# Two-step signalling of the up weights' low parts, and the last batch's logits with the gate's weights stationary, in an attention, MoE and FFN kernel

**Trace summary.** The page is one execution under the profiler, slowest core; times in us unless marked ns, Lnnn a source line. Parts: engine busy times, 40 slices in busy tenths (PEclk is TensorE's granted clock), DMA queues, the critical chain, the costliest instruction groups (busy, mean ns, idle before and its releaser), DMA issues.

```text
span 2041.2 us, 36256 instructions
## 1 busy us (share of the span) xinstructions
PE 2025.9 (99%) x12403; PEld 1809.6 (89%) x12403; DVE 1194.3 (59%) x2726; ACT 633.4 (31%) x1756; POOL 1168.9 (57%) x1451
## 2 busy tenths in 40 slices
PE   8999999999999999999999999999999999999999
PEld 6788999999999999989989999989999989998998
DVE  8876766555554555566554555554555567667666
ACT  8972232222222222232222222222222243334332
POOL 3425555555556656576555556655555576667551
PEclk9999999999999999999999999999999999999999
DMA  5311111111111111105211111111111115111211
GB/s 172 126 66 42 42 42 42 41 52 41 51 41 41 41 52 41 51 24 130 66 52 41 51 41 41 41 49 43 51 42 41 41 44 127 58 53 59 71 42 47
DMA packets 79888, 114.31 MB, mean 56 GB/s; under 512 B 44352, under 2 KB 53056, under 8 KB 79808
## 3 DMA queue, kind: packets, MB, share of 16 engines
q1 hardware_dynamic: 79808, 113.28, 17.4%
HBM read 103.83 MB, written 9.44 MB: 55 GB/s over the span
## 4 chain that ended last, share of the span: by engine, by line
PE 95%; DVE 2%; POOL 1%; ACT 1%; issue 1%; DMA 0%; SPq 0%; ACTq 0%; DVEq 0%; POOLq 0%
PE bank L1273 16%; PE bank L1274 16%; PE bank L1275 16%; PE bank L1251 14%; PE bank L1254 14%; PE bank L1253 14%; PE bank L1192 1%; PE bank L1170 1%; PE bank L1162 1%; PE bank L1205 1%; DVE sc L822 1%; DVE sc L806 1%; POOL up_lo L418 0%; ACT sc L590 0%; POOL x_lo L539 0%
## 5 line engine op out<-in xcount | busy, mean ns | idle before, releaser
L906 DVE SCALAR_TENSOR_TENSOR acc<-bank,gate,acc 128x512 f32<-128x512 f32 x495 | 371.6, 751 | 569.2 <-PE bank L1275 569.2
L1251 PE MATMUL bank<-x_hi,up_hi 128*128 128x256 f32 (+1 forms) x2240 | 662.4, 296 | 2.1 <-POOL up_lo L418 1.9
L1254 PE MATMUL bank<-x_hi,up_lo 128*128 128x256 f32 (+1 forms) x2240 | 663.5, 296 | 0.0
L1253 PE MATMUL bank<-x_lo,up_hi 128*128 128x256 f32 (+1 forms) x2240 | 662.9, 296 | 0.0
L1274 PE MATMUL bank<-down_lo,hs_hi 128*128 128x512 f32 x1440 | 568.0, 394 | 0.0
L1273 PE MATMUL bank<-down_hi,hs_hi 128*128 128x512 f32 x1440 | 567.5, 394 | 0.4 <-DVE hs_lo L1020 0.4
L1275 PE MATMUL bank<-down_hi,hs_lo 128*128 128x512 f32 x1440 | 560.2, 389 | 0.0
L1251 PEld LDWEIGHTS bank<-x_hi,up_hi 128*128 128x128 f32 x2240 | 424.4, 189 | 30.8 <-POOL up_lo L418 2.8
L1253 PEld LDWEIGHTS bank<-x_lo,up_hi 128*128 128x128 f32 x2240 | 424.5, 189 | 24.2
L1254 PEld LDWEIGHTS bank<-x_hi,up_lo 128*128 128x128 f32 x2240 | 424.4, 189 | 0.0
L418 POOL TENSOR_TENSOR up_lo<-stage_up,up_hi 128x256 fp32r<-128x256 f32 x546 | 385.5, 743 | 6.3
(11 more groups left out here) (116 smaller groups left out, 1807.0 us busy)
## 6 DMA issues: line engine op xcount, KB each, us to landing
stage_up<-w_up SPq DMA_DIRECT2D x80, 512.0 KB, 3.4
stage_down<-w_down SPq DMA_DIRECT2D x80, 512.0 KB, 3.4
qk<-qk SPq DMA_DIRECT2D x15, 608.0 KB, 3.7
v_nat<-v SPq DMA_DIRECT2D x16, 320.0 KB, 2.9
x_mem<-x_turned SPq DMA_DIRECT2D x72, 64.0 KB, 2.2
xr<-x_mem SPq DMA_DIRECT2D x16, 256.0 KB, 5.2
result<-acc SPq DMA_DIRECT2D x16, 256.0 KB, 3.1
xr<-x_mem SPq DMA_DIRECT2D x4, 128.0 KB, 4.2
```

The lines of the kernel that those rows point to most:

```text
L906: last = d.scalar_tensor_tensor(out=to, in0=y[:, :], scalar=share(g, tile, e), in1=to, op0=ALU.mult, op1=ALU.add)
L1251: m.matmul(to[:, 0:n], up_hi[s][:, w], x_hi[u][:, x], start=first and c == 0, stop=False, skip_group_check=True)
L1253: m.matmul(to[:, 0:n], up_hi[s][:, w], x_lo[u][:, x], start=False, stop=False, skip_group_check=True)
L1254: last = m.matmul(to[:, 0:n], up_lo[s][:, w], x_hi[u][:, x], start=False, stop=c == 1, skip_group_check=True)
```

**Old kernel.**

| | before |
|---|---|
| time, median of 3 (lowest to highest) | 2042.44 us (2042.12 to 2042.73) |
| profiled execution: time, span | 2042.95 us, 2041.2 us |
| PE busy | 2025.9 us (99%) |
| PE weight loads (PEld) busy | 1809.6 us (89%) |
| DVE busy | 1194.3 us (59%) |
| POOL busy | 1168.9 us (57%) |
| ACT busy | 633.4 us (31%) |
| share of PE in the chain that ended last | 95% |
| PE idle for POOL's `up_lo` (L418), whole span | 1.9 us, in 2 waits |

**Computes.**

```python
def _attn_ref(q, k, v):
    rel = pos[:, None] - pos[None, :]
    bias = slopes[:, None, None] * (-np.abs(rel).astype(np.float32))[None, :, :]
    mask = (rel >= 0) & (rel < 128)
    scores = np.where(mask, scale * (q @ k.T) + bias, -1e9)
    attn = np.exp(scores - max); attn /= attn.sum(-1) + 1e-9
    return attn @ v

def _moe_ref(x, w_gate, w1, w2):
    logits = x @ w_gate
    P = np.exp(logits - logits.max())
    for _ in range(8):
        P /= P.sum(1, keepdims=True) + 1e-09
        P /= P.sum(0, keepdims=True) + 1e-09
        P *= N / E
    for e in range(E):
        out += P[:, e:e + 1] * (np.maximum(x @ w1[e], 0.0) @ w2[e])

def _moe2_ref(x, w_in, w_out):
    h = x @ w_in
    return np.maximum(0.01 * h, h) @ w_out
```

**Change tried.** POOL makes the seven low parts of a granule's up weights in the order in which the products use them (B11, T1, B21, T2, B22, T3, T4), and signals `up_split` after the third and after the seventh; PE waits for the first signal before a granule's first product, and for the second before its fourth. The last batch's logits are taken differently: for each of the two ranges of tokens (256 and 320), four matmuls keep a 32-column block of the gate's weights stationary, of which the first 8 columns hold weights and the rest zeros, and move the tokens through it, each writing 32 partitions of a bank. ACT copies the bank to SBUF, and small matmuls with a 0/1 matrix `sel` as the moving operand add the four blocks and turn the result into the old layout. For that, `wg` has rows of 32 columns, which POOL clears at the start before the load, and DVE makes `sel` from the identity.

```diff
@@ -42,6 +42,7 @@
     OPS = 7
     A11, A12, A22, S1, S2, S3, S4 = range(OPS)
     B11, B21, B22, T1, T2, T3, T4 = range(OPS)
+    TAKEN = (B11, T1, B21, T2, B22, T3, T4)
     G1 = MOE_GRANULES
     F0 = 2 * MOE_GRANULES
     F1 = F0 + FFN_GRANULES
@@ -87,7 +88,8 @@
         ident = place("ident", P)
         ones = place("ones", P)
         gate = place("gate", 2 * TILES * E)
-        wg = place("wg", KD * E)
+        wg = place("wg", KD * P // 4)
+        sel = place("sel", E)
         row_sum = place("row_sum", 2 * TILES)
         row_inv = place("row_inv", 2 * TILES)
         col_part = place("col_part", E)
@@ -110,6 +112,8 @@
         pt_sb = place("pt_sb", 4 * 512)
         rel = place("rel", 2 * P)
         assert at[0] <= acc1_end
+        at[0] = acc1_at
+        lt_sb = [place(f"lt_sb{n}", NU[1]) for n in range(2)]
         xs = []
         for u in range(2):
             at[0] = x_at[u] + OPS * 2 * NU[u] * 4
@@ -125,7 +129,7 @@
         bank = [ctx.enter_context(nc.psum_tensor(f"bank{i}", [P, 512], fp32)) for i in range(8)]
         b_s, b_tail, b_p, b_o = (bank[0:2], bank[3:5]), bank[2], bank[5:7], bank[7]
         b_a, b_b, b_c, b_y, b_m = (bank[0], bank[1]), bank[7], (bank[3], bank[4]), (bank[5], bank[6]), bank[2]
-        MAXT, NEGM, COLS = 160, 300, 304
+        MAXT, NEGM, COLS, LT = 160, 300, 304, 2 * TAIL
 
         def sem(name):
             return ctx.enter_context(nc.semaphore(name))
@@ -135,7 +139,8 @@
         v_ready = [sem(f"v_ready{s}") for s in range(2)]
         const_set, rel_ready, bias_mul, bias_sel, ident_ready = (
             sem(n) for n in ("const_set", "rel_ready", "bias_mul", "bias_sel", "ident_ready"))
-        wg_ready = sem("wg_ready")
+        wg_clear, wg_ready, sel_ready, lt_done, lt_copied = (
+            sem(n) for n in ("wg_clear", "wg_ready", "sel_ready", "lt_done", "lt_copied"))
         s_done, biased, exp_done, eps_added, inv_done, normed = (
             sem(n) for n in ("s_done", "biased", "exp_done", "eps_added", "inv_done", "normed"))
         p_tr, pt_copied, pv_done, o_done = (sem(n) for n in ("p_tr", "pt_copied", "pv_done", "o_done"))
@@ -257,7 +262,7 @@
 
             def next_up(n, source):
 
-                sp.wait_ge(up_split, n)
+                sp.wait_ge(up_split, 2 * n)
                 sp.dma_start(stage_up[:, 0:4 * FG], w_up[ds(source, 1), :, :].rearrange("o p c -> p (o c)")
                              ).then_inc(up_ready, 16)
 
@@ -293,7 +298,8 @@
             load_qk(1, 1, first=True)
             load_v(1, 1, first=True)
             load_weights(0)
-            sp.dma_start(wg[:, :].rearrange("p (k e) -> p k e", e=E),
+            sp.wait_ge(wg_clear, 1)
+            sp.dma_start(wg[:, :].rearrange("p (k e) -> p k e", e=P // 4)[:, :, 0:E],
                          w_gate.rearrange("(k p) e -> p k e", p=P)).then_inc(wg_ready, 16)
             load_qk(2, 0)
 
@@ -380,6 +386,7 @@
             g = nc.gpsimd
             g.iota(rel[:, :], pattern=[[-1, 2 * P]], base=P, channel_multiplier=1,
                    allow_small_or_imprecise_dtypes=True).then_inc(rel_ready, 1)
+            g.memset(wg[:, :], 0.0).then_inc(wg_clear, 1)
             g.memset(ones[:, :], 1.0)
             g.memset(ident[:, :], 0.0).then_inc(const_set, 1)
             pool.wait_ge(const_set, 1)
@@ -413,10 +420,11 @@
                 pool.wait_ge(w_step, base + 3)
                 g.tensor_copy(up_hi[s][:, :], stage_up[:, FG:]).then_inc(w_step, 1)
                 pool.wait_ge(w_step, base + 4)
-                for op in range(OPS):
+                for n, op in enumerate(TAKEN):
                     part = slice(op * FG, (op + 1) * FG)
                     last = g.tensor_tensor(up_lo[s][:, part], raw(op), up_hi[s][:, part], ALU.subtract)
-                last.then_inc(up_split, 1)
+                    if n in (2, OPS - 1):
+                        last.then_inc(up_split, 1)
 
             def split_down(n, s):
 
@@ -450,12 +458,13 @@
                 pool.wait_ge(w_step, base + 3)
                 g.tensor_copy(up_hi[n][:, 3 * FG:], stage_up[:, 4 * FG:]).then_inc(w_step, 1)
                 pool.wait_ge(w_step, base + 4)
-                for op in range(OPS):
-                    if op in (0, 2, 3, 5):
-                        at(i + (1 if op < 3 else 2), {0: 1, 2: 2, 3: 0, 5: 1}[op])
+                for j, op in enumerate(TAKEN):
+                    if j in (0, 2, 3, 5):
+                        at(i + (1 if j < 3 else 2), {0: 1, 2: 2, 3: 0, 5: 1}[j])
                     part = slice(op * FG, (op + 1) * FG)
                     last = g.tensor_tensor(up_lo[n][:, part], raw(op), up_hi[n][:, part], ALU.subtract)
-                last.then_inc(up_split, 1)
+                    if j in (2, OPS - 1):
+                        last.then_inc(up_split, 1)
                 at(i + 2, 2)
                 pool.wait_ge(down_ready, 16 * (n + 1))
                 g.tensor_copy(down_hi[n][:, :], stage_down[:, :]).then_inc(w_step, 1)
@@ -688,12 +697,20 @@
                 at0 = f * 2 * NU[u] + half * NU[u]
                 return slice(at0, at0 + NU[u])
 
+            def copy_lt(k, n):
+
+                if isinstance(k, int) and k == 0:
+                    act.wait_ge(lt_done, n + 1)
+                    a.activation(lt_sb[n][:, 0:NU[n]], b_m[:, LT:LT + NU[n]], ACT.Copy).then_inc(lt_copied, 1)
+
             def unit(k, u, phase=None):
 
                 n = NU[u]
                 early_copies(k, u)
+                copy_lt(k, 0)
                 casts(phase, k, 0)
                 copy_u2(k, u)
+                copy_lt(k, 1)
                 act.wait_ge(c11_done, k + 1)
                 a.activation(hs_hi[u][:, hidden_part(u, 0, 0)], b_b[:, 0:n], ACT.Relu).then_inc(hi_done, 1)
                 casts(phase, k, 1)
@@ -849,6 +866,9 @@
                     bias_scores(i + 1, 1, 1 - s, after)
                     normalise(i + 1, 0, 1 - s)
 
+            dve.wait_ge(ident_ready, 1)
+            d.reduce_sum(sel[:, :], ident[:, :].rearrange("p (j c) -> p c j", c=P // 4)[:, 0:E, :], AX.X
+                         ).then_inc(sel_ready, 1)
             dve.wait_ge(bias_sel, 1)
             bias_scores(0, 0, 0, 0)
             bias_scores(0, 1, 0, 0)
@@ -1203,7 +1223,26 @@
                 for kd in range(KD):
                     x = b * HALF + kd * S + t
                     last = m.matmul(b_tail[p0:p0 + rows, c:c + E], x_raw[:, x:x + rows],
-                                    wg[:, kd * E:(kd + 1) * E], start=kd == 0, stop=kd == KD - 1)
+                                    wg[:, kd * P // 4:kd * P // 4 + E], start=kd == 0, stop=kd == KD - 1)
+
+            def last_logits(n):
+
+                for kd in range(KD):
+                    rows = slice(kd * P // 4, (kd + 1) * P // 4)
+                    x = (B - 1) * HALF + kd * S + NU[0] * n
+                    last = m.matmul(b_m[rows, LT:LT + NU[n]], wg[:, rows], x_raw[:, x:x + NU[n]], start=True, stop=True)
+                last.then_inc(lt_done, 1)
+
+            def last_logit_tiles(n):
+
+                pe.wait_ge(sel_ready, 1)
+                pe.wait_ge(lt_copied, n + 1)
+                for tile in range(TILES):
+                    for half, t, rows, p0 in token_parts(tile):
+                        if half == 1 and (t >= NU[0]) == n:
+                            c = logits_at(TILES + tile)
+                            last = m.matmul(b_m[p0:p0 + rows, c:c + E], lt_sb[n][:, t - n * NU[0]:t - n * NU[0] + rows],
+                                            sel[:, :], start=True, stop=True)
                 return last
 
             def step(i, s, first=False, last=False):
@@ -1316,7 +1355,7 @@
                         down(*prev, t0 + t)
 
                 if u == 0:
-                    pe.wait_ge(up_split, k // 2 + 1)
+                    pe.wait_ge(up_split, k + 1)
                 if not early:
 
                     pe.wait_ge(lo_done, 4 * k - 4)
@@ -1328,29 +1367,28 @@
                 product(c_bank, u, s, S1, T1, True).then_inc(c_done, 1)
                 if isinstance(k, int) and k == 0:
                     pe.wait_ge(o_done, ITERS)
-                    logits(B - 1, 0)
+                    last_logits(0)
                 tile(0)
                 operand_ready(k, 2)
                 product(b_b, u, s, A12, B21, True).then_inc(b_done, 1)
-                if isinstance(k, int) and k == 0:
-                    logits(B - 1, 1)
                 pe.wait_ge(t1_copied, k + 1)
+                if u == 0:
+                    pe.wait_ge(up_split, k + 2)
                 operand_ready(k, 3)
                 product(a_bank, u, s, S2, T2, False).then_inc(a_done, 1)
                 if isinstance(k, int) and k == 0:
-                    logits(B - 1, 2)
+                    last_logit_tiles(0)
+                    last_logits(1)
                 tile(1)
                 gating(k, 1)
                 pe.wait_ge(t5_copied, k + 1)
                 operand_ready(k, 4)
                 product(c_bank, u, s, S4, B22, False).then_inc(c_done, 1)
```

(4 more changed lines are left out.)

**Effect.** The kernel needs nearly the same time, 0.17% less.

The changed kernel took 2039.28 us (median of 18 runs, 2038.08 to 2041.29) against 2042.61 us for the kernel before in the same comparison (18 runs, 2042.07 to 2044.02): a ratio of 0.9983, interval 0.9977 to 0.9990. That is 3.33 us less by the medians and 3.5 us by the ratio, with an interval of 2.0 to 4.7 us. Compared again on two other occasions it was 3.76 us (ratio 0.9981, 0.9972 to 0.9990) and 4.70 us (0.9980, 0.9971 to 0.9989) under the kernel before by the medians; by the ratios the three gains are 3.5, 3.9 and 4.1 us. The profiled execution took 2039.54 us, with a span of 2036.8 us, where before it was 2042.95 and 2041.2 us.

What follows compares the result with a forecast made beforehand. PE is busy 99% of the span, so only shortening PE's work or waits moves the end. Waits 2.4 us plus logits 0.3 us give 2.7 us less, so 2039.7 us, range 2037.6 to 2041.6 us.

Steps and rivals of the forecast that it cites:

- The waits: PE's two waits for POOL's last low part, 0.75 and 1.17 us: both go, regaining 1.0 and 1.4 us, together 2.4 us.
- The third part suffices: Up weights' low parts: the third is ready 2.8 us before the seventh, more than either PE wait.
- The second signal costs nothing: PE's wait for all seven low parts: the signal comes two products and a tile later and should cost nothing.
- The logits: Last batch's logits on PE: 4.6 us before, 4.3 us in the new form if blocks overlap their neighbours; saves 0.3 us.
- all four blocks at once: Alternative for the new logits' matmuls: all four blocks run together, saving nearly 2 us, time 2038.2 us; no separate chance given.
- The half clock: Clock of 0.51 ending near 141.2 us: first old logits piece takes 1.2 us, first new token range about 1.7 us.
- Slack at the start: Kernel start: clearing `wg` fits in slack, since scores wait for q and k; no cost put down.

**Why the prediction was right, and which term was off.**

The prediction was 2039.7 us, within 0.2% of the kernel before, from two gains of 2.4 and 0.3 us. The measured time was 2039.28 us against 2042.61 us. The main cause is that PE no longer waits for POOL's low parts at two granules. From the end of the first unit of the experts (the one with the logits in it) to the end of the span, the three traces of kernels with one signal, after all seven low parts, take 1892.8 to 1892.9 us; the eight of kernels with an early signal as well, else built alike there, take 1890.3 to 1890.5 us, 2.4 us less. The second cause is that the last batch's logits take 1.50 us less of PE, because four matmuls with 32 columns of weights run side by side.

- **The waits (forecast 2.4 us): right.** The prediction took the two waits of 0.75 and 1.17 us, and added the gap that the modelled ends hide and the slow first matmul. In the changed kernel the gap from the last down matmul's start to the first product's start is 0.22 and 0.23 us, where it was 1.14 us (1673.38 to 1674.52 us) and 1.56 us (1863.50 to 1865.06 us):

```profile
1673.38 0.39 PE L1275 MATMUL bank<-down_hi,hs_lo 128*128 128x512 f32 x1
...
1863.50 0.39 PE L1275 MATMUL bank<-down_hi,hs_lo 128*128 128x512 f32 x1
```

With 0.11 us for each slow first matmul that is 2.5 us. With the signalling alone the kernel took 2040.58 us, and with two signals in the old order 2040.19 us, against 2042.55 us: 2.0 and 2.4 us less.

- **The third part suffices: right, but the order was not needed.** The prediction gave the early signal 2.8 us of lead, more than either wait. The kernel with the old order, signalled after the fourth part, has 2.1 us of lead, more than either wait too; it took 2040.19 us against 2040.58 us with the new order, and the stretch behind the first unit is the same in both (1890.4 and 1890.5 us).

- **The second signal costs nothing: right.** One more wait in each of 80 granules shows nowhere among PE's waits, and the 2.4 us are kept in full.

- **The logits (forecast 4.6 us down to 4.3 us): the new form was sized too dear.** This is the term that failed. The prediction took from attention (eight records of 256 columns in 1.06 us, each matmul with 64 rows of weights, so that two share the array) that a matmul overlaps only its neighbour. By that, the first range of tokens would cost 1.1 us at the full clock, and 1.7 us where the clock is at half. But in the trace of the kernel before, those attention records start two at a time, four times; the timeline of PE, asked for windows that end at 125.0, 125.2 and 125.4 us, counts those begun by then (one line of each):

```profile
124.79 0.49 PE L1162 MATMUL bank<-qk 64*128 64x256 f32 x2
124.79 0.70 PE L1162 MATMUL bank<-qk 64*128 64x256 f32 x4
124.79 0.92 PE L1162 MATMUL bank<-qk 64*128 64x256 f32 x6
```

Four slots of two are what each half of the array does by working its own four passes down beside the other, not what a chain of neighbours does. With the new logits, the four matmuls of the first range (256 tokens) took 0.57 us in four blocks; put into one block they took 1.84 us, and into two blocks 0.98 and 1.00 us, in either order. A float32 matmul has two records, or passes, in the trace, and all four times fit 0.213 us for every pass of the fullest block plus 0.14 us. The second range (320 tokens) took 0.67 us, where 1.3 us had been put down. Together the ranges cost 1.24 us at the full clock, where the prediction's terms give 2.4 us; those 1.2 us are nearly all that lies between the forecast gain of 0.3 us and the measured 1.5 us. The prediction did name this case, all four blocks at once, and put the logits' saving at nearly 2 us and the time at 2038.2 us. That was the true mechanism, held for less likely, though its saving was put 0.4 us too high. In the Trainium skill, the page "TensorEngine Tiling (Array Packing)", section Theoretical Speedup, gives up to 4x for a small dimension of at most 32; this case's traces agree, with 1.84 us against 0.57 us, 3.2x, the 0.14 us that do not shrink included.

- **The half clock: taken for a property of the kernel.** The prediction charged 1.2 us for the first old piece and 1.7 us for the first new range, by a granted clock of 0.51 in that window of one trace. In a second trace of the unchanged kernel the clock was 1.00 there and the first unit took 9.43 us in place of 10.97 us; in a second trace of the changed one it was 0.50 and its first unit took 9.45 us in place of 7.93 us. Both kernels meet it in some executions and lose as much by it (1.54 and 1.52 us), so nothing of a difference should be worked out from it. It moved the sum by only 0.2 us, because it was charged to both sides (0.4 us to the old pieces, 0.6 us to the new). At the full clock the new form measures 1.50 us less (9.43 to 7.93 us), by the median of the kernel with the new logits alone 1.7 us (2040.84 against 2042.55 us).

- **Slack at the start: not contradicted.** The trace of the changed kernel leaves attention 1.06 us later than that of the kernel before, but a second trace of the kernel before leaves it at 138.25 us, as late as the changed one's 138.37 us, and the kernel with the new logits alone, which has the same start as the changed one, at 137.07 us. Over all traces, attention ends between 137.3 and 138.8 us with the old start (four traces) and between 137.1 and 138.4 us with the new one (eight): the spread is from execution to execution.

- **The sum.** 2.4 + 1.5 is 3.9 us, where 2.7 us was forecast; measured were 3.3, 3.8 and 4.7 us in three comparisons, all above the forecast. The main term and the direction were right by their mechanism. That the forecast time came within 0.4 us of the measured 2039.28 us is partly luck: this comparison gave the smallest gain of the three, and one of 3.9 us would have missed the forecast gain by 1.2 us.

**What to carry to other kernels.**

When a producer makes its pieces in a row and the consumer waits for the last, signal after those that the first products need: here both waits, 0.75 and 1.17 us, went with a lead of 2.1 us as well as with one of 2.8 us, and the pieces need not even be reordered. For a float32 product with few output columns whose contraction is taken in several parts, keep the few columns stationary as narrow 32-column blocks and send each part of the contraction to its own 32 output partitions, then add the parts with small matmuls: 0.57 us where the same matmuls in one block took 1.84 us. Where the medians of two kernels are too noisy, cut the traces at the same instructions and compare the stretches: here that measured 2.4 us within 0.2 us, where the interval of the times was 0.4 to 4.1 us. Before a clock or a start-up delay goes into a sum, take a second trace of the same kernel; here one such accident was worth 1.5 us, over a third of the change.

**What the runs showed of the hardware that was not expected.**

- Matmuls to different blocks of 32 output partitions did not hold each other up, for 1, 2 and 4 blocks: 0.213 us for each pass of 256 float32 columns in the fullest block, plus a remainder of 0.14 us (1.84, 0.98 to 1.00 and 0.57 us). Two ranges behind each other pay the remainder once (1.10 us for 16 records). With two matmuls for one block followed by two for another, a matmul for the other block started 14 ns behind the first, ahead of the second.

- The granted clock of the window is not the whole tale early in the program. Six float32 transposes near 10 us took 0.87 us in the trace of the kernel before and 1.54 us in its second trace, 1.8 times as long, though the clock column says 1.00. The eight that follow took 1.97 us in both traces; in the first, the clock column reads 0.50 there. First the trace of the kernel before, then its second trace:

```profile
10.05 0.87 PE L1170 MATMUL bank<-ident,sc 128*128 128x128 f32 x6 [2.27 <-DVE sc L822]
...
12.41 1.97 PE L1170 MATMUL bank<-ident,sc 128*128 128x128 f32 x8
```

```profile
9.93 1.54 PE L1170 MATMUL bank<-ident,sc 128*128 128x128 f32 x6 [2.34 <-DVE sc L822]
...
12.98 1.97 PE L1170 MATMUL bank<-ident,sc 128*128 128x128 f32 x8
```

```profile
10.00:11.40 1.40, 1.40 (x7) 1.07 (x7) 1.18 (x8) 0.54 (x3) 0.00 (x0) 1.00 1.07 391
```

The last row is the window of the second trace. By its pace the second execution was at the half clock (1.2 GHz) there without a record of it: the first clock record of that trace begins at 15.83 us, and where there is none the column reads 1.00. The 12 traces fall into two groups. In five the six transposes take 0.87 or 0.88 us, and attention ends at 137.1 to 137.6 us; in the other seven they take 1.54 us, and attention ends at 138.1 to 138.8 us. Both groups have traces with and without the change. This is most of the spread at the start, and the half clock in the first unit came in three of the five and in none of the seven. What puts an execution into one group or the other was not settled. In the Trainium skill, the page "TensorE: Matmul & The Clock Gate", section Seeing it yourself, warns that the trace's clock events have been seen to be unreliable; these rows agree.
